# Channel products in plain fp32 with 64 stationary columns on either half of the array, in place of split fp32r products

## The edit

Both layers of the channel stage multiply the plain fp32 tiles. Each product of 128 stationary columns becomes two matmuls of 64 stationary columns, one for each half of the output's partitions, alternating. The high and low tiles, the operations that make them and their semaphores are removed, and the tiles' places in SBUF follow one another without them. Apart from the channel stage, the second token product issues its matmuls in another order (those that need no low part of H1 ahead of that wait), and two sums of the second row block are made somewhat later on VectorE.

```diff
             def product(s, w, v, x):
-                W, V, i = (W_h[s % WSLOTS], W_l[s % WSLOTS]), (V_h[s // NM], V_l[s // NM]), range(KH2)
-                split3(product_bank[x], i, lambda k: W[0][:, w, k, :], lambda k: W[1][:, w, k, :],
-                       lambda k: V[0][:, v, k, :], lambda k: V[1][:, v, k, :]).then_inc(g_m, 1)
+
+                for k in range(KH2):
+                    for r in range(2):
+                        rows = slice(r * HALF, (r + 1) * HALF)
+                        last = pe.matmul(product_bank[x][rows, :], W_raw[s % WSLOTS][:, w, k, rows], V_raw[s // NM][:, v, k, :],
+                                         start=k == 0, stop=k == KH2 - 1)
+                last.then_inc(g_m, 1)
+
+            def add_rows(out, s, j, cols, start, stop):
+
+                for k in range(2):
+                    for r in range(2):
+                        toks = slice(j * P + r * HALF, j * P + (r + 1) * HALF)
+                        last = pe.matmul(out[r * HALF:(r + 1) * HALF, cols], HID[s % 2][:, k, toks], C2[s % CSLOTS][:, k, cols],
+                                         start=start and k == 0, stop=stop and k == 1, skip_group_check=True)
+                return last
 
             def second(s, j):
 
                 if j == 0:
-                    pe.wait_ge(g_lo, 4 * s + 4)
-                    pe.wait_ge(c2_lo, s + 1)
+                    pe.wait_ge(g_hid, 4 * s + 4)
+                    pe.wait_ge(ld_c2[s % CSLOTS], 16 * (s // CSLOTS + 1))
...
-                toks = slice(j * P, (j + 1) * P)
-                H, C = (HID_h[s % 2], HID_l[s % 2]), (C2_h[s % CSLOTS], C2_l[s % CSLOTS])
-                split3(bank[j], range(2), lambda k: H[0][:, k, toks], lambda k: H[1][:, k, toks],
-                       lambda k: C[0][:, k, :], lambda k: C[1][:, k, :], s % NM == 0,
-                       s % NM == NM - 1 or (s, j) == (STEPS - 2, TQ - 1)).then_inc(g_c2, 1)
+                add_rows(bank[j], s, j, slice(0, DM), s % NM == 0,
+                         s % NM == NM - 1 or (s, j) == (STEPS - 2, TQ - 1)).then_inc(g_c2, 1)
...
             for s in range(STEPS):
-                pe.wait_ge(w_lo, s + 1)
+                pe.wait_ge(*((w_sum1, 4) if s == 1 else (w_sum, 4 * max(s, 1))))
                 if s % NM == 0:
-                    pe.wait_ge(v_lo, (s // NM + 1) * GT)
+                    pe.wait_ge(v_sum, 4 * (s // NM + 1) * GT)
...
-            def column_highs(g, i):
...
-            def row_highs(s):
...
-            def second_highs(s):
...
                 for i, (n, half) in enumerate(QUARTERS):
                     act.wait_ge(g_raw, 4 * s + (i + 1))
-                    act.activation(*own(s, n, half), ACT.Relu).then_inc(g_hi, 1)
+                    act.activation(*own(s, n, half), ACT.Relu).then_inc(g_hid, 1)
...
-            def row_lows(s):
...
-            def second_lows(s):
...
-            def low(s, i):
```

More of the change, by code:

```diff
@@ L249, in program @@
         US0, vc = at("US0", [P, TQ, DM], F32, region1)
-        V_h, V_l, V_raw = [None] * NG, [None] * NG, [None] * NG
+        V_raw = [None] * NG
         def columns_at(g, at_):
-            V_raw[g], _ = at(f"V_raw{g}", [P, NB7, KH2, GS], F32, at_)
-            V_l[g], p = at(f"V_l{g}", [P, NB7, KH2, GS], F32R, at_)
-            V_h[g], p = at(f"V_h{g}", [P, NB7, KH2, GS], F32R, p)
+            V_raw[g], p = at(f"V_raw{g}", [P, NB7, KH2, GS], F32, at_)
             return p
@@ L260, in program @@
         assert hid <= windows_at + PAIRS // 2 * NW * KC * 4
-        W_h, W_l, W_raw = [None] * WSLOTS, [None] * WSLOTS, [None] * WSLOTS
+        W_raw = [None] * WSLOTS
         def rows_at(i, at_):
-            W_raw[i], _ = at(f"W_raw{i}", [P, NB7, KH2, P], F32, at_)
-            W_l[i], p = at(f"W_l{i}", [P, NB7, KH2, P], F32R, at_)
-            W_h[i], p = at(f"W_h{i}", [P, NB7, KH2, P], F32R, p)
+            W_raw[i], p = at(f"W_raw{i}", [P, NB7, KH2, P], F32, at_)
             return p
@@ L270, in program @@
         p = rows_at(1, rows_at(0, region4))
-        C2_h, C2_l, C2_raw = [None] * CSLOTS, [None] * CSLOTS, [None] * CSLOTS
+        C2 = [None] * CSLOTS
         for i in range(CSLOTS):
[L273 to L278, removed]
+            C2[i], p = at(f"C2_{i}", [P, 2, DM], F32, p)
+        HID, HID_raw = [None] * 2, [None] * 2
+        HID[0], _ = at("HID0", [P, 2, S], F32, hid)
+        HID[1], p = at("HID1", [P, 2, S], F32, p)
         for i in (1, 0):
-            HID_raw[i], _ = at(f"HID_raw{i}", [P, 2, S], F32, p)
-            HID_l[i], p = at(f"HID_l{i}", [P, 2, S], F32R, p)
+            HID_raw[i], p = at(f"HID_raw{i}", [P, 2, S], F32, p)
         assert max(endA, endM, p) <= nc.sbuf_usable_end, (endA, endM, p, nc.sbuf_usable_end)
@@ L316, in program @@
         ld_c2 = [sem(f"ld_c2{i}") for i in range(CSLOTS)]
-        w_sum = sem("w_sum"); w_sum1 = sem("w_sum1"); w_hi = sem("w_hi"); w_lo = sem("w_lo")
-        c2_hi = sem("c2_hi"); c2_lo = sem("c2_lo")
+        w_sum = sem("w_sum"); w_sum1 = sem("w_sum1")
         v_w = sem("v_w")
@@ L365, in program @@
         ld_us = [sem(f"ld_us{t}") for t in range(TQ)]
-        v_t = sem("v_t"); v_raw = sem("v_raw"); v_sum = sem("v_sum"); v_hi = sem("v_hi"); v_lo = sem("v_lo")
+        v_t = sem("v_t"); v_raw = sem("v_raw"); v_sum = sem("v_sum")
         g_m = sem("g_m"); g_u1 = sem("g_u1"); g_u2 = sem("g_u2"); g_u3 = sem("g_u3"); g_u4 = sem("g_u4"); g_raw = sem("g_raw")
-        g_hi = sem("g_hi"); g_lo = sem("g_lo")
+        g_hid = sem("g_hid")
         g_c2 = sem("g_c2"); g_o = sem("g_o"); g_last = sem("g_last")
@@ L539, in load_second @@
                     sp.wait_ge(g_c2, TQ * (s - CSLOTS + 1))
-                sp.dma_start(C2_raw[s % CSLOTS][:, :, :].rearrange("p a n -> p (a n)"),
+                sp.dma_start(C2[s % CSLOTS][:, :, :].rearrange("p a n -> p (a n)"),
                              ch2_d[:, (s % NM) * 2 * DM:(s % NM + 1) * 2 * DM]).then_inc(ld_c2[s % CSLOTS], 16)
@@ L725, in column_sums @@
                 pool.tensor_tensor(V[T4], V[T2], V[B21], ALU.subtract).then_inc(v_sum, 1)
[L727 to L733, removed]
             def row_sums(s):
@@ L786, in _ @@
                         column_sums(0, t - 2)
-                        if t == 3:
-                            column_lows(0, 0)
                         if t == 4:
                             row_sums(0)
-            pool.wait_ge(w_lo, 2)
             for s in range(2, STEPS):
@@ L1063, in m_token2 @@
                 if t < 2:
-                    pe.wait_ge(m_hl, b * KT + (m + 1))
+                    pe.wait_ge(m_hh, b * KT + (m + 1))
                     pe.wait_ge(m_xn, b * TQ + TQ)
@@ L1069, in m_token2 @@
                 toks = slice(t * P, (t + 1) * P)
-                last = split3(banks[t % len(banks)], [m], lambda k: tok2_h[:, k, toks], lambda k: tok2_l[:, k, toks],
-                              lambda k: H1_h[:, k, :], lambda k: H1_l[:, k, :], m == 0, m == KT - 1)
+                out = banks[t % len(banks)]
+                mm(out, tok2_h[:, m, toks], H1_h[:, m, :], m == 0, False)
+                mm(out, tok2_l[:, m, toks], H1_h[:, m, :], False, False)
+                if t < 2:
+                    pe.wait_ge(m_hl, b * KT + (m + 1))
+                last = mm(out, tok2_h[:, m, toks], H1_l[:, m, :], False, m == KT - 1)
                 if m == KT - 1:
@@ L1217, in second_half @@
                 cols = slice(half * DM // 2, (half + 1) * DM // 2)
[L1218 to L1226, removed]
+                add_rows(ps_o if half == 1 else bank[j], s, j, cols, half == 1, True).then_inc(g_half, 1)
             def between_products(s, i):
@@ L1394, in column_raw @@
                                ACT.Copy).then_inc(v_raw, 1)
-            def column_highs(g, i):
[L1397 to L1400, removed]
-            def row_highs(s):
-                act.wait_ge(*((w_sum1, 4) if s == 1 else (w_sum, 4 * max(s, 1))))
-                act.activation(W_h[s % WSLOTS][:, :, :, :], W_raw[s % WSLOTS][:, :, :, :], ACT.Copy).then_inc(w_hi, 1)
-            def second_highs(s):
-                act.wait_ge(ld_c2[s % CSLOTS], 16 * (s // CSLOTS + 1))
-                act.activation(C2_h[s % CSLOTS][:, :, :], C2_raw[s % CSLOTS][:, :, :], ACT.Copy).then_inc(c2_hi, 1)
             def turns(k, which):
@@ L1464, in sequence @@
                         turns(k, slice(1, 2))
-                        if k in COLUMNS_AT:
-                            column_highs(0, COLUMNS_AT.index(k))
                 m_out_hi(b, TQ - 1)
@@ L1471, in sequence @@
                     act.activation(H1_h[:, m, :], bank[2 * m], ACT.Relu).then_inc(m_hh, 1)
[L1472 to L1475, removed]
                 for t in range(TQ):
@@ L1504, in own @@
             def own(s, n, half):
-                return HID_h[s % 2][:, n, half * GS:(half + 1) * GS], HID_raw[s % 2][:, n, half * GS:(half + 1) * GS]
+                return HID[s % 2][:, n, half * GS:(half + 1) * GS], HID_raw[s % 2][:, n, half * GS:(half + 1) * GS]
             def turned(s, i):
```

(40 more changed lines are left out.)

## What the kernel has to compute

```python
def _moe2_ref(x, w_tok1, w_tok2, w_ch1, w_ch2):   # x: 2 x 768 x 512, w_ch1: 512 x 1536, w_ch2: 1536 x 512, all float32
    xt = x.transpose(0, 2, 1)
    h = np.maximum(xt @ w_tok1, 0.0) @ w_tok2
    u = x + h.transpose(0, 2, 1)
    h2 = np.maximum(u @ w_ch1, 0.0) @ w_ch2
    return (u + h2).astype(np.float32)
```

## The kernel as it stood

| | |
|---|---|
| median of 3 runs | 430.8 us (430.65 to 432.31) |
| profiled execution's own time | 432.81 us |
| its span | 431.0 us |
| granted TensorE clock, mean | 0.996 |
| TensorE matmul busy | 422.1 us (98%) x3224 |
| VectorE / ScalarE / GpSimd busy | 292.6 / 226.1 / 146.4 us |
| chain of waits: share of TensorE | 92% |

### Profiler output for the unedited kernel

One profiled execution on the slowest core, in us unless ns is written; L12 is line 12 of the kernel. 1 busy time (PEld: TensorE's weight loads), 2 busy tenths in 40 slices (PEclk: granted clock), 3 DMA queues, 4 the chain that ended last, 5 costly groups with the idle time before them and its releaser, 6 DMA issues.

```text
span 431.0 us, 8347 instructions
## 1 busy us (share of the span) xinstructions
PE 422.1 (98%) x3224; PEld 363.4 (84%) x3224; DVE 292.6 (68%) x522; ACT 226.1 (52%) x578; POOL 146.4 (34%) x161
## 2 busy tenths in 40 slices
PE   7899999999999999999999999999999999999997
PEld 3569998888777999888877998898999899889886
DVE  4793579885498446976877885767675857565354
ACT  6796567763279646876936452444433324324120
POOL 5898946100248320002392575223212023200000
PEclk8999999999999999999999999999999999999999
DMA  8974380000880500000331003113212162301103
GB/s 284 340 246 136 83 322 2 2 2 0 271 335 8 167 3 0 2 2 0 100 99 49 17 33 99 50 49 97 70 36 91 56 222 65 99 0 50 49 2 146
DMA packets 14799, 39.66 MB, mean 92 GB/s; under 512 B 1656, under 2 KB 3368, under 8 KB 14760
## 3 DMA queue, kind: packets, MB, share of 16 engines
q1 hardware_dynamic: 14328, 38.60, 27.0%
q10 hardware_dynamic: 432, 0.52, 0.3%
HBM read 33.56 MB, written 4.72 MB: 89 GB/s over the span
## 4 chain that ended last, share of the span: by engine, by line
PE 92%; DVE 4%; DMA 1%; issue 1%; ACT 1%; SPq 0%
PE ps_s L802 31%; PE ps_o L802 20%; PE ps_x L802 16%; PE ps_t L802 11%; PE ps_t L991 4%; PE ps_s L977 3%; PE ps_s L978 2%; PE ps_t L874 2%; DMA QT<-in_qT 1%; PE ps_x L1008 1%; DVE nmaxA L1541 1%; ACT PA L1270 1%; DVE vsum L1717 1%; PE ps_s L1082 0%; DVE V_l L1728 0%
## 5 line engine op out<-in xcount | busy, mean ns | idle before, releaser
L1520 ACT ACTIVATE HID_h<-HID_raw 128x384 fp32r<-128x384 f32 x48 | 25.2, 526 | 72.3 <-DVE HID_raw L1897 32.3
L740 POOL TENSOR_TENSOR W_raw<-W_raw 128x256 f32<-128x256 f32 x11 | 12.1, 1097 | 96.8 <-DMA W_raw<-in_ch 86.8
L1270 ACT ACTIVATE PA<-ps_s,nmaxA 128x120 f32<-128x120 f32 x96 | 34.1, 399 | 8.8 <-DVE nmaxA L1541 8.5
L802 PE MATMUL ps_s<-C_h,HID_l 128*128 128x512 f32 x96 | 37.8, 393 | 0.0
L802 PE MATMUL ps_s<-C_l,HID_h 128*128 128x512 f32 x96 | 37.7, 393 | 0.0
L802 PE MATMUL ps_s<-C_h,HID_h 128*128 128x512 f32 x96 | 37.6, 392 | 0.0
L1886 DVE SCALAR_TENSOR_TENSOR HID_l<-HID_raw,HID_h 128x384 fp32r<-128x384 f32 x48 | 27.9, 586 | 12.5 <-ACT HID_h L1520 10.2
L802 PE MATMUL ps_o<-V_h,W_h 128*128 128x384 f32 x96 | 32.8, 342 | 0.1
L1645 DVE TENSOR_REDUCE nmaxM<-ps_s 128x1 f32<-128x640 f32 (+5 forms) x28 | 26.8, 956 | 9.0 <-PE ps_s L978 8.8
L802 PE MATMUL ps_o<-V_h,W_l 128*128 128x384 f32 x96 | 32.4, 337 | 0.0
L802 PE MATMUL ps_o<-V_l,W_h 128*128 128x384 f32 x96 | 32.3, 337 | 0.0
(11 more groups left out here) (271 smaller groups left out, 1245.6 us busy)
## 6 DMA issues: line engine op xcount, KB each, us to landing
VW<-in_vw SPq DMA_DIRECT2D x12, 512.0 KB, 8.4
W_raw<-in_ch SPq DMA_DIRECT2D x12, 512.0 KB, 3.5
C_raw<-in_ch SPq DMA_DIRECT2D x12, 512.0 KB, 3.9
VT<-in_vT SPq DMA_DIRECT2D x8, 384.0 KB, 8.0
out_x<-US SPq DMA_DIRECT2D x11, 256.0 KB, 3.0
QT<-in_qT SPq DMA_DIRECT2D x7, 384.0 KB, 6.6
KP<-in_kT SPq DMA_DIRECT2D x6, 384.0 KB, 6.9
raw<-in_tok SPq DMA_DIRECT2D x4, 384.0 KB, 3.1
```

Source lines behind the costliest of these rows:

```text
L802: return pe.matmul(out, lhsT, rhs, start=start, stop=stop)
L1270: last = act.activation(PA[:, u % NPA, j, :], ps_s[u % 2][:, j % 2, (j // 2) * KC:(j // 2 + 1) * KC], ACT.Exp, bias=nmaxA[:, u % 4, j:j + ...
L1520: act.activation(*own(s, n, half), ACT.Relu).then_inc(g_hi, 1)
```

## Forecast, written ahead of the run

The prediction took TensorE's matmul issue to bound the channel stage: 187.6 us falling to 118 us, about 70 us less, with 4 us given back for VectorE's additions. It forecast 365 us, range 357 to 378.

## On the chip

Change in run time: +9.9%.

The kernel became slower: 474.37 us (474.04 to 474.51, 4 runs) against 431.28 us (430.65 to 432.31, 4 runs), a ratio of 1.0995 with a 95% interval of 1.097 to 1.1021, or 43 us.

What follows compares the result with a forecast made beforehand.

Steps and rivals of the forecast that it cites:

- TensorE's issue sets the stage's length: Channel stage: matmul follows matmul with no idle time, filling the span's last 194 us, with 187.6 us of issue.
- the price of the new matmuls: Channel stage: each plain fp32 half-width matmul takes 0.164 us for 384 columns, 0.219 us for 512; sum 118 us.
- The rival: Channel stage: halves do not overlap at 384 and 512 columns; stage 236 us, kernel about 479 us; slower given 0.07.
- The allowance of 4 us for VectorE's additions: Channel-stage steps shrink to about 9.8 us while seven additions of about 0.55 us stay; 4 us of gain returned.
- the removed copies lie off the path: High and low copies on ScalarE, VectorE and GpSimd were not ahead of TensorE; removal only leaves those engines less loaded.

## Review

### Why the prediction was wrong

The main cause of the slowdown: a plain fp32 matmul makes two passes over its moving columns at two clocks per column, four clocks per column for 128 stationary columns, while the three fp32r matmuls that it replaces need about 3.3 (3 x 0.175 us for 384 columns at the granted 2.4 GHz). A product went from 1.05 to 1.29 us and a second-layer group from 1.38 to 1.72 us; 84 and 72 of them make 44.6 us, and the kernel became 43 us slower.

**That TensorE's issue sets the stage's length** was right. In the stage the trace shows TensorE idle for 0.09 us before and not at all after, and with half of the contraction terms left out the kernel fell from 474.4 to 359.2 us, within 1 us of what the missing matmuls cost.

**The step that failed is the price of the new matmuls.** The prediction read a row of the expert-values product, plain fp32 with 64 stationary columns on alternate halves, 24 in 1.53 us, as 24 matmuls of 0.055 us each, and scaled that to a stage of 118 us in place of 187.6 us. The row counts records, and each plain fp32 matmul has two: the trace has 336 records of that form, the code issues 168 matmuls, and 12 of them where the row says x24. At 0.11 us per matmul the same scaling gives 0.33 us for 384 columns, twice the sum, 236 us; measured were 84 x 1.29 + 72 x 1.72 = 232 us. Counting the matmuls in the code beside the row would have turned the forecast from 365 to about 479 us, before any allowance for VectorE.

**The rival**, that a matmul costs twice as much at 384 and 512 columns because the halves do not overlap, named nearly the right time, 479 us, by a wrong mechanism. The price per column is the same at 128 columns, and the halves do overlap: with every matmul put on one half the kernel took 706.6 us. The trace of the kernel before shows that too, in the starts of single records: those of the expert values come in pairs, 6 to 7 ns apart, with 0.11 us from pair to pair. But overlap only recovers what splitting the width gave up: with the halves joined to full-width plain fp32 the kernel took 472.9 us, next to the same. The Trainium skill, page "TensorEngine Tiling (Array Packing)", section "When to Use Tiling", counts a stationary width of 64 as a case for twofold column tiling. The run on one half agrees with the factor (2.58 us against 1.29 us per product), but with 128 stationary columns to serve, full width has the same use of the array. The page "Perfetto Trace Analysis" of the Trainium skill, section "Engine Utilization", states half the array's rate for a mode that it calls FP32_LOW_HIGH. No run here shows whether plain fp32 is that mode; it reached less than half of fp32r's rate, with 1.29 us for two terms of 384 columns against 2 x 0.175 us, 3.7 times as long.

**The allowance of 4 us for VectorE's additions** in a shorter step was too large: with half of the contraction terms left out, TensorE's work in the stage is 116 us, close to the 118 us of the forecast; steps of 9.67 us passed with at most about 1 us lost, and the kernel took 359.2 us. Had the matmuls cost what the prediction took, its 365 us would have been about 6 us too high.

**That the removed copies lie off the path** was right: 131 us less busy time on VectorE, ScalarE and GpSimd bought nothing that the end shows. Two moves in the token part that came with the change did gain, about 1.1 us. The second token product's matmuls in their new order start 0.27 and 0.24 us sooner behind the ones ahead of them, in the two batch items. And in the kernel before TensorE stood idle for VectorE's `X_l`, behind a row sum that the change makes later; the distance from the matmul ahead to this one fell from 0.73 to 0.23 us, and from this one to the next from 0.34 to 0.23 us:

```profile
226.51 0.50 PE L802 MATMUL ps_s<-X_l,tok_h 128*128 128x512 f32 x1 [0.34 <-DVE X_l L1687]
```

### What to carry to other kernels

Before scaling a row of the profile, count in the code how many instructions of the program it stands for: a plain fp32 matmul shows as two. In this kernel three fp32r matmuls on high and low parts cost 1.05 us where plain fp32 costs 1.29 us, so with TensorE as the limit the split pays even though it keeps three other engines busy. Splitting a full-width matmul onto two halves gains nothing when the moving columns are the same, and it costs time wherever half-width and full-width matmuls alternate.

### What the runs showed of the hardware

Going between stationary widths of 128 and 64 columns costs time of its own. With the second layer alone in plain fp32 halves, each stretch of it between full-width fp32r products took about 0.35 us more than its matmuls, 15 us over the kernel. So the second layer alone cost 39 us, where both layers together cost 43 us. The type is not what costs there, on the way in at least: from the last fp32r matmul of the token product to the first plain fp32 matmul of the channel stage it took 0.24 us at full width and 0.33 us onto halves, with 0.23 us the distance of two fp32r matmuls. In the kernel before, too, the last plain fp32 transpose of full width ahead of the half-width expert values took 0.20 us to the next start, and 0.11 us ahead of another transpose. No run changed the second layer alone at full width, which would have tested it by itself.
